# Attention: where GpSimd splits the fourth piece of w_in in a pair of heads

**Profile.** The page is one execution under the profiler, slowest core; times in us unless marked ns, Lnnn a source line. Parts: engine busy times, 40 slices in busy tenths (PEclk is TensorE's granted clock), DMA queues, the critical chain, the costliest instruction groups (busy, mean ns, idle before and its releaser), DMA issues.

```text
span 1019.6 us, 19281 instructions
## 1 busy us (share of the span) xinstructions
PE 994.8 (98%) x6731; PEld 828.7 (81%) x6731; DVE 627.0 (61%) x1220; ACT 585.8 (57%) x922; POOL 418.3 (41%) x725
## 2 busy tenths in 40 slices
PE   7999999999998999999999999999999999999996
PEld 5888888888886888888888888889978888888884
DVE  5888888888885334322322232235787777777773
ACT  4888787787774333322322232233548888888883
POOL 4777778778783000000000000000008866666763
PEclk9999999999999999999999999999999999999999
DMA  4322322322213110010011001005389157351110
GB/s 115 80 61 71 86 55 71 87 61 69 59 30 95 42 52 1 21 42 21 1 42 42 0 21 42 22 1 161 124 328 401 49 196 283 116 197 41 34 41 34
DMA packets 85385, 84.04 MB, mean 82 GB/s; under 512 B 49711, under 2 KB 64559, under 8 KB 85298
## 3 DMA queue, kind: packets, MB, share of 16 engines
q1 hardware_dynamic: 81778, 72.41, 23.9%
q0 software_dynamic: 3520, 10.49, 3.0%
HBM read 69.24 MB, written 15.21 MB: 83 GB/s over the span
## 4 chain that ended last, share of the span: by engine, by line
PE 66%; DVE 1%; SPq 0%; issue 0%; ACT 0%; DMA 0%; POOL 0%; ACTq 0%; POOLq 0%; DVEq 0%
PE y_ps L1167 19%; PE h_ps L1150 19%; PE y_ps L1231 16%; PE row_ps L1231 8%; PE h_ps L1262 2%; PE row_ps L1136 2%; PE y_ps L1221 1%; SPq L969 0%; SPq L965 0%; DMA y_rows<-r_buf 0%; DVE g_lo L1488 0%; ACT r_buf L1335 0%; PE h_ps L1136 0%; POOL out_dram L1058 0%; DVE y_row L1701 0%
## 5 line engine op out<-in xcount | busy, mean ns | idle before, releaser
L1483 DVE TENSOR_TENSOR g_buf<-r_buf 128x512 f32<-128x512 f32 (+1 forms) x80 | 51.1, 638 | 220.5 <-ACT r_buf L1335 219.8
L1335 ACT ACTIVATE r_buf<-h_ps 128x512 f32<-128x512 f32 (+1 forms) x80 | 44.4, 555 | 234.1 <-PE h_ps L1150 231.9
L951 POOL TENSOR_TENSOR w_lo<-w_experts,w_hi 128x2048 fp32r<-128x2048 f32 x20 | 126.2, 6309 | 73.9 <-ACT w_hi L1394 73.7
L1394 ACT ACTIVATE w_hi<-w_experts 128x2048 fp32r (+1 forms) x100 | 150.4, 1564 | 0.5 <-PE row_ps L1231 0.5
L1069 POOL MEMSET ones<- 128x128 bf16 x1 | 0.2, 210 | 356.9 <-DVE x_lo L1469 356.9
L477 ACT ACTIVATE e_sb<-s_sb,stats,live 128x576 f32<-128x576 f32 x144 | 124.5, 865 | 37.8 <-POOL stats L265 36.5
L951 DVE TENSOR_TENSOR w_lo<-w_experts,w_hi 128x1024 fp32r<-128x1024 f32 (+1 forms) x80 | 137.0, 1754 | 5.3 <-ACT w_hi L1394 5.0
L1150 PE MATMUL h_ps<-x_hi,w_in_hi 128*128 128x512 f32 (+1 forms) x320 | 119.9, 375 | 2.3 <-DVE x_lo L1469 2.3
L1167 PE MATMUL y_ps<-g_hi,w_out_hi 128*128 128x512 f32 (+1 forms) x320 | 118.0, 369 | 0.9 <-DVE g_lo L1488 0.9
L1150 PE MATMUL h_ps<-x_hi,w_in_lo 128*128 128x512 f32 (+1 forms) x320 | 117.9, 368 | 0.0
L1150 PE MATMUL h_ps<-x_lo,w_in_hi 128*128 128x512 f32 (+1 forms) x320 | 117.8, 368 | 0.0
(11 more groups left out here) (251 smaller groups left out, 2217.8 us busy)
## 6 DMA issues: line engine op xcount, KB each, us to landing
w_experts<-in_moe_w_dram SPq DMA_DIRECT2D x18, 2048.0 KB, 13.9
y_rows<-y_row SPq DMA_DIRECT2D x36, 128.0 KB, 2.4
k_raw<-in_k_dram SPq DMA_DIRECT2D x32, 128.0 KB, 3.1
q_raw<-in_q_dram SPq DMA_DIRECT2D x32, 128.0 KB, 2.9
w_raw<-in_moe_w_in_dram SPq DMA_DIRECT2D x16, 256.0 KB, 3.2
v_nat<-in_v_dram SPq DMA_DIRECT2D x16, 256.0 KB, 2.6
y_T<-in_moe_w_out_dram SPq DMA_DIRECT2D x16, 256.0 KB, 2.7
y_early<-y_row SPq DMA_DIRECT2D x32, 128.0 KB, 2.4
```

The costliest lines, as they stand in the source:

```text
L951: alu.tensor_tensor(group_of(w_lo, g)[:, c0:c1], raw_group(buf, g)[:, c0:c1], group_of(w_hi, g)[:, c0:c1].bitcast(F32), ALU.subtract).then ...
L1394: nc.scalar.activation(group_of(w_hi, g)[:, c0:c1], raw_group(buf, g)[:, c0:c1], ACT.Copy).then_inc(hi_done, 1)
L1483: V.tensor_tensor(g_buf[:, 0:cols], r_buf[:, 0:cols], r_buf[:, 0:cols], ALU.mult).then_inc(sq_done, 1)
```

**Old kernel.**

| what | value |
|---|---|
| time, median of three | 1022.42 us |
| the profiled execution | 1021.32 us, span 1019.6 us |
| TensorE (PE) busy | 994.8 us, 98% |
| vector engine (DVE) busy | 627.0 us, 61% |
| ScalarE (ACT) busy | 585.8 us, 57% |
| GpSimd (POOL) busy | 418.3 us, 41% |

**Computes.**

```python
def _attn_ref(q, k, v, tau):            # (4, 8, 576, 64) each
    scale = 1.0 / np.sqrt(q.shape[-1])
    scores = scale * np.matmul(q, k.transpose(0, 1, 3, 2))
    thresh = np.max(scores, axis=-1, keepdims=True) - tau
    scores = np.where(scores >= thresh, scores, -1000000000.0)
    scores = scores - np.max(scores, axis=-1, keepdims=True)
    attn = np.exp(scores)
    attn = attn / (np.sum(attn, axis=-1, keepdims=True) + 1e-09)
    return np.matmul(attn, v).astype(np.float32)

def _moe_ref(x, w_in, w_out):           # 2304 tokens, 512 -> 2048 -> 512
    h = x @ w_in
    r = np.maximum(h, 0.0)
    g = r * r
    return (g @ w_out).astype(np.float32)

# then _moe2_ref: 8 experts of 512 -> 1024 -> 512; each token goes to the
# argmax of its gate, with a softmax factor and a sigmoid output gate
```

**Modification.** In GpSimd's list the piece of step 3 is no longer split behind the thresholds of step 3 but behind those of step 4. Pieces 0, 1 and 2 stay. The arithmetic is the same.

```diff
                     if c == 0 and i >= 1:
                         add_eps(i - 1)
                     cuts(i, c)
-                    if c < LAST:
+
+                    if c < LAST - 1:
                         split_w(i, c)
+                    elif c == LAST:
+                        split_w(i, LAST - 1)
             add_eps(PAIRS - 1)
```

**After the run.** New time over old: 0.9959, so close to no change.

The changed kernel takes 1017.99 us in the median of six runs (1017.34 to 1018.5), against 1021.59 us for the kernel before in the same comparison (six runs). The ratio is 0.9959, with a 95% interval of 0.9949 to 0.997: faster by 0.41%, 3.6 us.

The account below looks back on a forecast made before the run. The prediction put the change in attention only, at 18.56 us a pair and mostly set by TensorE's ordered work; about 0.2 us in each of 15 pairs, 3 us at most, taken as 2.5, gave 1019.9 us, range 1016.5 to 1023.0.

Parts of the forecast that it names:

- The term that carries the sum: In attention, TensorE's 0.24 us stand and the vector engine's 0.19 us wait should go: about 0.2 us in each of 15 pairs.
- The exponential starts about 1 us sooner: Last step of a pair: without the subtraction, the bias runs right behind the maximum, so ScalarE's exponential starts about 1 us sooner.
- Little of this is on the path: In attention, most of the exponential's roughly 1 us earlier start saves no time; it holds only the copy of transposed probabilities.
- the vector engine's wait of 0.90 us: At 198.59 us, the 0.90 us wait is for scores ending TensorE's ordered work, whose transposes an earlier mask released.
- About 0.2 us in each of 15 pairs, 3 us at most: Attention's gain from removing TensorE's 0.24 us stand and the vector engine's 0.19 us wait; 2.5 us was taken.
- The later load should cost almost nothing: The w_in load behind the moved subtraction arrives near 202.5 us, GpSimd wants it at 202.44; later biases have 0.6 us slack.
- The strongest way to slower: Loads landing late, up to 3.9 us, delay next biases and exponentials 0.3 us a pair, 4.5 together: 1026.9 us; slower 0.12.
- stalls don't show in every pair: In attention, such stalls do not show in every pair, so 2.5 us was taken instead of 3 us at most.

**Why the prediction was right.**

The forecast was 1019.9 us, 2.5 us under the 1022.42 us of three runs, within 1016.5 to 1023.0 us; the kernel took 1017.99 us, 3.6 us under the 1021.59 us of six runs beside it. Direction, range and mechanism hold. The term that carries the sum was mis-sized and put on the wrong pairs, and that it came near is partly luck.

**Main cause.** In every second pair of heads before the change, GpSimd's subtraction for the fourth piece took 0.92 us and held up the bias of step 4. The exponential that waits for this bias started 0.38 us behind TensorE's next scores, and the copy of transposed blocks behind it in ScalarE's list ended too late for TensorE, which lost 0.44 us there (0.42 us of it in the length of a pair). Behind the change the subtraction is out of the way and every pair takes about 18.56 us, where every second one took 18.98 us: seven pairs give 2.98 us. The decisive number is from a kernel that kept the split, the late bias and the long mask, and only put that copy ahead of the exponential in ScalarE's list: 1017.65 us, the whole gain against the 1021.3 us of the kernel before in that comparison. With the third piece's cast and subtraction done a second time in the old place, and the fourth piece left in the new one, the kernel took 1022.54 us.

**"The exponential starts about 1 us sooner."** Right: against TensorE's scores it moved by 0.94 us, from 0.38 us behind to 0.56 us ahead.

**Little of this is on the path, and the vector engine's wait of 0.90 us is not the exponential's doing.** Right. It waits 1.10 us for those scores now, as TensorE's list of that step is as long as before. Whoever took the 1.49 us of ScalarE's idling, or these 0.90 us, for the gain in 15 pairs would have forecast 13 to 22 us.

**"About 0.2 us in each of 15 pairs, 3 us at most."** This step failed in size and in place. The idle times of the profile (0.24 us of TensorE, 0.19 us of the vector engine) were taken as the cost. The stand cost 0.44 us: with the six transposes in one run it is 0.71 us from their start to TensorE's next work, and with two runs of three it was 1.15 us. It came in seven pairs and not in 15. Twice the cost on half the pairs gave 2.98 us, next to the forecast's 3 us at most: that is luck. The last pair was left out of the sum. The forecast let attention run to about 309 us; it ended at 317.58 us, and the longest stand was at 310.80 us: there the stand of 1.63 us fell to 0.35 us, and attention's last 22 us became 1.29 us shorter (0.56 and 0.73). The first pair ended 0.44 us later; 0.10 us of it is there at the first maximum (12.66 us against 12.56), and 0.43 us at the scores of its step 4 (25.79 us against 25.36), ahead of the place at 26.76 us that the first moved instruction had. It is thus not the moved split's doing. Most of the 0.43 us comes up near 22 us, where the same four score matmuls took 0.79 us and not 0.54 (0.84 or 0.85 us earlier on, in both kernels); in the profiles of the six kernels the first pair's reciprocal lies anywhere from 32.35 to 33.07 us.

The whole sum is 2.98 + 1.29 - 0.44, which is 3.83 us at the end of attention, and 3.5 us are left in the span. At the start of the dense stage the granted clock of TensorE was 0.50 for about 3.4 us in the profile of the kernel after and 1.00 in that of the kernel before, and over this stretch 0.73 us were lost again. From there the two stay about 3.1 us apart up to the issue of the last write of the output; the other 0.4 us lies behind it. The profiles of all four kernels with the gain have this fall of the clock, and the two without the gain have it not, though TensorE stood 2.32 to 2.34 us ahead of it in all six. Why it fell in some stays open.

**The later load should cost almost nothing.** Right, and the arithmetic was close: the load was issued at 198.05 us and GpSimd took up its first piece at 201.28 us, 3.2 us later, with a median landing of 3.1 us and no wait shown. The strongest way to slower, that late loads hold the next biases, did not happen. In the kernel that did the third piece's operations twice GpSimd did wait for this load, 14 times and 7.8 us together, and the short pairs took no longer; and a kernel that doesn't split the fourth piece at all took 1017.65 us, only 0.3 us less.

**Why every second pair.** The forecast saw that stalls don't show in every pair, but gave no reason. The trace of before has one. In one pair the mask of the vector engine started without a gap (195.94 us) and the subtraction (196.15 us) came second: it took 0.92 us, where 0.46 us is usual. In the neighbouring pair the vector engine paused 0.27 us ahead of that mask for nothing that the profile shows, and the subtraction was first. GpSimd's timeline of that pair before the change, and then the vector engine's:

```profile
177.58 0.46 POOL L293 TENSOR_TENSOR w_in_lo<-w_raw,w_in_hi 128x128 fp32r<-128x128 f32 x1
178.02 0.81 POOL L265 TENSOR_SCALAR stats<-stats,minus_live 128x1 f32<-128x1 f32 x1
```

```profile
177.72 0.93 DVE L576 SCALAR_TENSOR_TENSOR probs<-s_sb,stats,e_sb 128x576 f32<-128x576 f32 x1 [0.27 <-issue]
```

The bias was done 0.46 us sooner against the scores than in the other pair, ScalarE idled 1.02 us and not 1.49 us, and TensorE did not stand. The Trainium skill, "SBUF — State Buffer", section "SBUF: two separate sides", says that the vector engine and GpSimd share a pair of ports that one of them holds for a whole instruction, and it counts a vector operation with two SBUF inputs among those that take it against a GpSimd operation that reads SBUF. The traces agree: the mask reads two such inputs, and whichever operation starts second ends late (0.92 us and not 0.46, or 0.93 us and not 0.81). That the order of the two starts decides which pair is long is read from the traces: before the change all eight subtractions of 0.91 or 0.92 us are in the eight pairs in which TensorE stood. The pause alone does not settle the order: in the last pair the vector engine paused 0.24 us too, and its mask was still first (307.46 and 307.68 us). The pause itself was not tried, and what it is stays open.

**What to carry to other kernels.**

When a filler operation sits ahead of a small one on a helper engine, follow what the small one releases to the end: through the list of the engine that waits, to the operation behind it, to the engine that needs that one. Here 1.49 us of idling was worth 0.42 us, in every second pair, and moving either the filler or the copy at the other end of the chain gave the same time. Compare distances between marks that come once per round, over several rounds, before multiplying one round's stall by their number: they also show what a broken run of short matmuls costs beyond the idle time that is printed.

**What the runs showed of the hardware that was not expected.**

- A stand of 0.24 us within six TensorE transposes delayed the work behind them by 0.44 us.
- GpSimd's subtraction of 128x128 took 0.46 us alone, and 0.91 or 0.92 us when a mask of the vector engine had started before it. The cast took 0.77 us, where 0.29 us is usual, when it stood between the bias and the thresholds. Waiting of this kind is inside an instruction's duration, and no idle time shows it.
- A pause of 0.26 to 0.31 us of the vector engine, for which the profile names no releaser, came in every second pair in both kernels (0.24 us in the last pair). Before the change the subtraction started ahead of the mask in the seven pairs with the longer pause; that the pause did this is argued and not shown.
- Behind a stand of TensorE of 2.32 to 2.34 us, the same in the profiles of all six kernels, the granted clock stayed at 1.00 in two of them and was 0.50 for about 3.4 us in four, where a matmul started every 0.43 us and not every 0.23 us.
